# Another order of VectorE's and ScalarE's operations in the fold phase of a retention and two-layer kernel

**Trace summary.** How to read it: one execution, slowest core, us unless ns; L and a number is a source line. 1 busy time by engine, 2 the same in 40 slices (tenths; PEclk the granted TensorE clock), 3 DMA queues, 4 the chain that set the end, 5 groups by cost and what they waited for, 6 DMA issues and landing times.

```text
span 1019.6 us, 16059 instructions
## 1 busy us (share of the span) xinstructions
PE 969.4 (95%) x6144; PEld 933.9 (92%) x6144; DVE 740.2 (73%) x1029; ACT 522.2 (51%) x836; POOL 145.0 (14%) x140
## 2 busy tenths in 40 slices
PE   7979999999999998999999998999999997999998
PEld 5758989899899997999999998899998997999998
DVE  5577888778867878997859589867355463598774
ACT  4344667757766889664444445444223231454452
POOL 1563110010010135000000035600000002200000
PEclk9889999999999999999999999899999999899999
DMA  9643552653554375426252523411313116144331
GB/s 324 208 163 112 160 160 97 202 168 113 175 165 144 126 266 192 155 76 220 78 217 93 214 87 128 163 55 55 117 55 114 49 57 232 58 170 146 133 141 62
DMA packets 78636, 143.99 MB, mean 141 GB/s; under 512 B 7520, under 2 KB 47200, under 8 KB 78560
## 3 DMA queue, kind: packets, MB, share of 16 engines
q1 hardware_dynamic: 76896, 140.87, 40.9%
q10 hardware_dynamic: 1664, 2.10, 0.6%
HBM read 90.51 MB, written 52.43 MB: 140 GB/s over the span
## 4 chain that ended last, share of the span: by engine, by line
PE 76%; DVE 11%; DMA 5%; ACT 4%; issue 3%; SPq 1%; ACTq 0%; DVEq 0%
PE ps L638 35%; PE ps L701 31%; PE ps L626 3%; PE ps L609 2%; PE ps L598 2%; DMA p_scratch<-p_buf 2%; PE ps L582 2%; DVE weights L1164 2%; DVE x_parts L1282 2%; DMA w_raw<-in_w 1%; DVE g_buf L1249 1%; DVE u_buf L1246 1%; DMA g_scratch<-g_last 1%; PE ps L605 1%; DVE raw L1265 1%
## 5 line engine op out<-in xcount | busy, mean ns | idle before, releaser
L638 PE MATMUL ps<-x_parts,weights 128*128 128x384 f32 x2688 | 483.0, 338 | 19.7 <-ACT p_buf L945 10.4
L638 PEld LDWEIGHTS ps<-x_parts,weights 128*128 128x128 f32 x2688 | 466.3, 189 | 30.0 <-ACT p_buf L945 11.3
L701 PE MATMUL ps<-x_parts,weights 128*128 128x384 f32 x2016 | 355.9, 338 | 10.1 <-issue 4.8
L701 PEld LDWEIGHTS ps<-x_parts,weights 128*128 128x128 f32 x2016 | 354.4, 190 | 11.6 <-issue 5.4
L900 ACT CAST x_parts<-raw 128x768 fp32r<-128x768 f32 x168 | 139.3, 837 | 167.8 <-PE ps L701 133.2
L1282 DVE TENSOR_TENSOR x_parts<-raw,x_parts 128x768 fp32r<-128x768 f32 x168 | 163.4, 978 | 57.4 <-ACT x_parts L900 57.1
L1331 DVE TENSOR_TENSOR p_buf<-ps,p_buf 128x384 f32<-128x384 f32 x96 | 53.2, 554 | 102.1 <-PE ps L638 88.9
L945 ACT COPY p_buf<-ps 128x384 f32<-128x384 f32 x96 | 46.0, 480 | 155.1 <-PE ps L638 106.7
L1265 DVE TENSOR_TENSOR raw<-raw 128x768 f32<-128x768 f32 x96 | 94.5, 984 | 0.8
L1107 POOL TENSOR_TENSOR raw_regions<-raw_regions 128x256 f32<-128x256 f32 x25 | 25.1, 1004 | 477.2 <-DMA raw_regions<-in_w_up 256.7
L871 ACT ACTIVATE u_buf<-g_buf,half 128x384 f32<-128x384 f32 x96 | 58.2, 615 | 56.8 <-DVE g_buf L1235 37.9
(11 more groups left out here) (71 smaller groups left out, 727.1 us busy)
## 6 DMA issues: line engine op xcount, KB each, us to landing
raw<-g_scratch SPq DMA_DIRECT2D x64, 384.0 KB, 5.1
g_scratch<-g_buf SPq DMA_DIRECT2D x96, 192.0 KB, 1.9
k_rows<-in_chunks SPq DMA_DIRECT2D x24, 512.0 KB, 4.6
p_scratch<-p_buf SPq DMA_DIRECT2D x64, 192.0 KB, 1.9
raw<-p_scratch SPq DMA_DIRECT2D x32, 384.0 KB, 6.5
raw_regions<-in_w_up SPq DMA_DIRECT2D x14, 512.0 KB, 4.3
k_cols<-in_chunks SPq DMA_DIRECT2D x24, 256.0 KB, 4.0
q_cols<-in_chunks SPq DMA_DIRECT2D x24, 256.0 KB, 4.1
```

Source lines behind the costliest of these rows:

```text
L638: last = nc.tensor.matmul(ps[:, bank, 0:TB], weights[:, region, op, w, kc * P:(kc + 1) * P], x_parts[:, slot, x, kc * TB:(kc + 1) * TB], s ...
L701: last = nc.tensor.matmul(ps[:, lo + mp, 0:TB], weights[:, region, op, w, mp * P:(mp + 1) * P], x_parts[:, slot, x, jj * TB:(jj + 1) * TB] ...
```

**Old kernel.**

- time, median of 3 (lowest to highest): 1020.99 us (1018.46 to 1022.85)
- the profiled execution, its own time: 1021.52 us
- its span in the profile: 1019.6 us
- mean granted clock of TensorE: 0.983
- busy: TensorE, VectorE, ScalarE, GpSimd: 95%, 73%, 51%, 14%
- fold phase in this execution: to 88.8 us from the start
- TensorE's waits up to 140 us, for VectorE: 5.7 for out_parts, 7.8 for probs at L598, 2.4 for state, 0.9 for x_parts

**Reference program.**

```python
def _attn_ref(q, k, v) -> np.ndarray:
    B, H, S, D = q.shape                      # (4, 8, 768, 64)
    gamma = 1.0 - 2.0 ** (-5.0 - np.arange(H, dtype=np.float32))
    scale = 1.0 / np.sqrt(D)
    state = np.zeros((B, H, D, D), dtype=np.float32)
    y = np.zeros_like(q)
    for t in range(S):
        state = gamma[None, :, None, None] * state + np.einsum('bhd,bhe->bhde', k[:, :, t], v[:, :, t])
        y[:, :, t] = scale * np.einsum('bhd,bhde->bhe', q[:, :, t], state)
    return y.astype(np.float32)

def _moe_ref(x, w_in, w_out):                 # 3072x512, 512x2048, 2048x512
    h = x @ w_in
    g = np.where(h >= 1, h, np.where(h <= -1, 0.0, (h + 1) ** 2 / 4))
    return (g @ w_out).astype(np.float32)

def _moe2_ref(x, w1, w2, w3, w_out):          # w1, w2: 512x1024; w3: 1024x1024; w_out: 1024x512
    a = x @ w1
    b = x @ w2
    h = a * b @ w3
    return (h @ w_out).astype(np.float32)

def reference(**kwargs):                      # moe, moe2, attn: the inputs of each part
    x = _attn_ref(**attn).transpose(0, 2, 1, 3).reshape(B * S, H * D)
    return _moe2_ref(_moe_ref(x, **moe), **moe2)
```

**Patch.** Only the order of operations in the lists of ScalarE and VectorE changes, in the fold phase and just after it; no operation is added or removed, and what each of them waits for stays. On VectorE the piece for half 8 moves behind the first chunk's `attn_y`. Its weight units, which stood at k = 5, 7, 9, 10, 11 and 12, move to k = 6, 8, 10, 12, 12 and 13, where the even ones follow an `attn_probs`; ScalarE's move to k = 5, 7, 9, 11, 12 and 13. The parts of operands 1 and 2, which stood together at k = 9, move apart: on ScalarE to 9 and 11, on VectorE to 11 and 13. ScalarE casts operands 6 and 5 ahead of the last fold row's copy, and VectorE takes both ahead of the first addition of the up phase.

```diff
--- before.py
+++ after.py
@@ -952,18 +952,19 @@
                     decay_state(k // 2 - 2)
                 if k + W3_SLOTS < len(FOLD_HALVES):
                     fold_piece(FOLD_NO["w3", k + W3_SLOTS])
+                if k == len(FOLD_HALVES) - 1:
+                    x_high(6, 0)
+                    x_high(5, 0)
                 if k in ROW_DONE_AT:
                     store_fold(ROW_DONE_AT[k])
-                if k in (5, 7, 9, 10, 11, 12):
-                    unit_high((5, 7, 9, 10, 11, 12).index(k))
-                if k == 9:
-                    x_high(1, 0)
-                    x_high(2, 0)
+                if k in (5, 7, 9, 11, 12, 13):
+                    unit_high((5, 7, 9, 11, 12, 13).index(k))
+                if k in (9, 11):
+                    x_high(1 if k == 9 else 2, 0)
 
             act.wait_ge(zeroed, 1)
-            x_high(6, 0)
             snap(C11, 0)
-            for p in PREP[3:]:
+            for p in PREP[4:]:
                 x_high(p, 0)
 
             act.wait_ge(fold_stored[0], 16 * J2 // 2)
@@ -1357,16 +1358,24 @@
                     (attn_probs, attn_y)[k % 2](k // 2 - 1)
                     if k % 2 and k // 2 - 1 >= CPB // 2:
                         x_sums(k // 2 - 1)
-                if k + W3_SLOTS < len(FOLD_HALVES):
+
+                if k == 3:
+                    fold_piece(FOLD_NO["w3", k + W3_SLOTS - 1])
+                if k + W3_SLOTS < len(FOLD_HALVES) and k != 2:
                     fold_piece(FOLD_NO["w3", k + W3_SLOTS])
-                if k in (5, 7, 9, 10, 11, 12):
-                    unit_low((5, 7, 9, 10, 11, 12).index(k))
-                if k == 9:
+                if k in (6, 8, 10, 12):
+                    unit_low((6, 8, 10, 12).index(k))
+                if k == 11:
                     x_low(1, 0)
+                if k == 12:
+                    unit_low(4)
+                if k == 13:
                     x_low(2, 0)
+                    unit_low(5)
             x_low(6, 0)
+            x_low(5, 0)
             add(C11, 0)
-            for p in PREP[3:]:
+            for p in PREP[4:]:
                 x_low(p, 0)
             for n in range(LAST + 1):
                 b, q = divmod(n, QUADS)
```

**Estimate beforehand.** TensorE paces the fold phase and loses time waiting for VectorE. The terms 2.1 + 2.8 + 1.5 + (5.6 - 1.4) + 2.0 + 0.9 sum to 13.5 us, taken as 13, giving 1008 us, range 1004 to 1013.5 us.

**Outcome.** Faster: a run takes 1.0% less time than it did.

| | before | after |
|---|---|---|
| time, median of 11 each on one chip | 1021.03 us | 1011.80 us |
| lowest to highest | 1018.46 to 1025.97 us | 1006.19 to 1017.93 us |
| ratio | | 0.9899, 95% interval 0.9875 to 0.9923 |
| profiled execution, its span | 1021.52, 1019.6 us | 1007.11, 1004.9 us |
| its mean granted clock | 0.983 | 0.991 |

By the ratio the change is worth 10.3 us (7.9 to 12.8).

What follows compares the result with a forecast made beforehand.

Steps and rivals of the forecast that it cites:

- The 3.19 us pair of operand parts: VectorE, fold phase: said to stand ahead of the fourth masking, holding up masked scores, and to follow it after the change.
- hardly: After the fold phase: from about 96 us TensorE hardly waits, so what the phase saves should reach the end.
- The wait for the state, 2.1 us: Fold phase, first chunk: with attn_y ahead of the piece for half 8, the state comes about 2.1 us sooner.
- The masked scores, 1.5 and 4.2 us: Fold phase: TensorE's waits of 1.53 and 5.59 us for masked scores go, counted as 1.5 + (5.6 - 1.4) us.
- the slow stretch behind them, 2.0 us: Fold phase: TensorE's slow 4.65 us from 69.51 us shrink by 2.0 us if the waits go.
- The new wait for the decayed state, estimated at 1.4 us: Fold phase, fifth chunk: TensorE now waits 1.4 us because ScalarE has other work before decaying the state.
- The slow stretches, 2.8 + 2.0 us: Fold phase: slow TensorE work at 26.61 and 28.62 us shrinks by 2.8 us, that from 69.51 us by 2.0 us.
- the forecast's terms for this stretch: First scores to up phase: the summed gains 2.1 + 2.8 + 1.5 + (5.6 - 1.4) + 2.0 us.
- Operand 6, 0.9 us: Just after the fold phase: TensorE's wait of 0.89 us for operand 6 goes, counted as 0.9 us.
- The rival, that loads can't come 8 us sooner: Fold phase: late pieces hold back decays, TensorE idles and slows as before; 1018 us; chance of within 0.5% 0.08.

**Why the prediction was right, and which terms were mis-sized.**

The prediction was 1008 us (1004 to 1013.5) for a kernel of 1021 us, by a gain of 13 us. Measured were 1011.8 us and a gain of 10.3 us (7.9 to 12.8), and 9.2 us (5.9 to 12.3) on a second chip. The direction and the range held; the sum was some 3 us too large.

Two readings of the old trace were loose. The 3.19 us pair of operand parts stood ahead of the fifth chunk's masking, not the fourth's. And TensorE still waits some 31 us behind 96 us, not "hardly"; but the changed kernel waits about as long there (29.5 and 29.9 us in two profiles), so most of the saving does reach the end. From the seventh chunk's scores to the end of the span it took 919.3 us before, 916.6 and 919.2 us in two profiles of the changed kernel, and 915.3 to 921.1 us over all eight profiles.

**Main cause.** TensorE no longer waits in the fold phase for short results that stood behind long, non-urgent work in VectorE's in-order list. In the trace the waits of 2.39 us (the first chunk's state), 1.53 and 5.59 us (masked scores) are gone, and 1.82 us for the decayed state remain: 2.39 + 1.53 + 5.59 - 1.82 = 7.7 us less idle. Span times granted clock, which leaves most of the clock's part out, fell by 8.1 us (standard error 0.7) on the second chip. The rest is clock: filling the waits of the old order with matmuls whose sums nothing reads gave 2.5 us (0.3 to 4.8). Together that is 10.2 us, and 10.3 us were measured. So close a match is partly luck: the 2.5 us has a wide interval and is net of the added matmuls, and the up phase's first stretch, 0.5 us longer in one profile and 0.1 us shorter in another, is not in the sum.

**The wait for the state, 2.1 us.** Right as to the mechanism: with attn_y ahead of the piece for half 8 the second scores began at 24.91 us right behind the fold matmuls. But as a term of its own, with its slow stretch, it measured nothing. With this move alone the kernel took 1.0000 (0.9975 to 1.0025) of the old time: VectorE then stood in a weight unit when the third chunk's scores came, and TensorE waited 2.27 us there and 6.72 us at the fifth chunk. In the trace of the whole change these waits are gone too. What the move adds there can't be read from the times: 0.9924 (0.9894 to 0.9954) with only the units and operands moved, 0.9899 (0.9875 to 0.9923) with everything.

**The masked scores, 1.5 and 4.2 us, and the slow stretch behind them, 2.0 us.** Moving the units and the operand parts alone gave 7.7 us (4.7 to 10.8), and this part of the sum says 1.5 + 4.2 + 2.0 = 7.7 us. The new wait for the decayed state, estimated at 1.4 us, was 1.82 us, and 0.51 and 1.23 us in two places in a second profile, for the reason named: the last piece, a row's copy, a unit and operand 1 ahead of it on ScalarE.

**The slow stretches, 2.8 + 2.0 us: mis-sized as an average.** They were read from the one profiled execution, whose mean clock was 0.983, and taken in full. They do vanish with the waits, and in that pair of profiles the whole 4.8 us is there: from the first scores to the up phase it took 72.98 us before and 59.77 us after, 13.2 us less, where the forecast's terms for this stretch add up to 12.6 us. But on average the old order most likely loses less. Filling its waits gave 2.5 us (0.3 to 4.8) and raised the mean clock by 0.0040, where that profile had lost 0.0067 of it in these places (6.8 us of clock, part of it while waiting). With the change the mean clock rose by 0.0008 (0.9870 to 0.9878, standard error 0.0012) on the second chip. In the profiles the stretch behind a wait of 2.3 to 2.4 us cost 3.0 us before, 1.6 us with only the units moved and 1.5 us with only the piece moved; the one behind 5.59 and 6.72 us cost 2.1 us both times (worked out from the starts of the matmuls behind the waits, less the same stretch of the changed kernel). How much of the 4.8 us is missing on average stays open.

**Operand 6, 0.9 us: failed.** Its wait went, and one of 2.33 us for ScalarE came: ScalarE waits until the last fold row's store has landed before the first relu, and the next snap stands behind that:

```profile
77.03 0.34 ACTq L814 DMA_DIRECT2D fold_scratch<-fold_sb  x1
82.83 0.62 ACT L871 ACTIVATE u_buf<-g_buf,half 128x384 f32<-128x384 f32 x1 [2.61 <-issue]
83.35 1.22 ACT L887 COPY g_buf<-ps 128x384 f32<-128x384 f32 x3
```

From the start of the up phase to the seventh chunk's scores it took 11.60 us before, and 12.07 and 11.52 us in two profiles of the changed kernel. So this term brought -0.5 and 0.1 us instead of 0.9, which is 0.8 to 1.4 us of the shortfall. With the wait for the store moved to where its source is overwritten it took 9.50 us. The row's store landed 5.7 us after its issue (the fastest of these eight stores took 2.0 us); two weight pieces and a chunk were loaded beside it, which may be why, but no run tests that.

**The rival, that loads can't come 8 us sooner, fell.** The DMA share from 50 to 60 us was 0.76 where it had been 0.98, and it was higher from 30 to 50 us (0.87, where it had been 0.41 and 0.81). ScalarE cast the last piece at 53.88 us, 5.9 us after the row in which SyncE issued its load:

```profile
48.02 0.33 SPq L321 DMA_DIRECT2D w_raw<-in_w  x1
```

Before it was 5.8 us from issue to cast (52.78 to 58.62 us). In the program each of these loads waits for a half that TensorE has finished, so they moved ahead with it.

**What to carry to other kernels.**

On an engine that works in order, put the short result that the bottleneck engine waits for ahead of bulk preparation whose buffer is needed much later, and move every such bulk piece: one move alone let the wait reappear at the next piece and measured nothing. Follow each removed wait to the next release in the chain, which may be a store that nobody needs yet. What idling costs in clock should be priced from several executions: one profile had lost 0.0067 of the mean clock in the waits' places, and filling the waits gave back 0.0040 on average.

**What the runs showed of the hardware that was not expected.**

The slow stretch behind a wait of nearly the same length differs between executions. The two windows of the kernel before from 20 to 40 us, behind a wait of 2.39 us:

```profile
20.00:30.00 10.00, 7.61 (x61) 6.18 (x58) 6.17 (x11) 2.96 (x5) 6.79 (x8) 0.81 0.96 323
30.00:40.00 10.00, 10.00 (x78) 8.02 (x76) 3.15 (x7) 3.23 (x5) 3.76 (x5) 0.85 0.41 128
```

And those of the kernel with only the units and operands moved, behind a wait of 2.25 us:

```profile
20.00:30.00 10.00, 7.75 (x65) 6.06 (x64) 6.48 (x10) 2.96 (x5) 6.37 (x8) 0.87 0.87 293
30.00:40.00 10.00, 10.00 (x83) 8.14 (x82) 3.91 (x8) 3.98 (x7) 5.19 (x7) 0.96 0.55 173
```

With 1.00 as 2.4 GHz and the low level as 1.2 GHz, the first lost (0.19 + 0.15) x 10 = 3.4 us of clock, the second (0.13 + 0.04) x 10 = 1.7 us. The changed kernel waited 1.82 and 2.33 us in its profiled execution and stayed at 1.00. That the cause is idling and not the order of the work is shown by the kernel with filled waits: its clock stayed at 1.00 in the same places, and its mean clock over 12 executions was 0.0040 higher. Nor is it the load traffic: the kernel before had a clock of 1.00 at a DMA share of 0.98 (50 to 60 us) and 0.80 at a share of 0.00:

```profile
60.00:70.00 10.00, 4.41 (x30) 3.45 (x29) 9.93 (x10) 8.08 (x10) 8.99 (x8) 0.86 0.30 110
70.00:80.00 10.00, 10.00 (x76) 8.34 (x76) 6.99 (x11) 2.86 (x5) 1.97 (x1) 0.80 0.00 0
```

The Trainium skill, page "TensorE: Matmul & The Clock Gate", section "What's actually happening", says that "the default state is throttled, and activity releases the throttle", and that the number of slow matmuls differs from run to run for one kernel. The profiles here agree: 3.4 and 1.7 us lost behind nearly equal waits.
